# Routing of tokens to experts: once after the dense layer, or per token tile inside its last unit

### What is the reference?

```python
# dense: N, D, E, F = 1536, 512, 4, 1024
p = domain_probs / (domain_probs.sum(-1, keepdims=True) + 1e-09)
for e in range(E):
    h = np.maximum(x @ w1[e], 0.0)
    out += p[:, e:e + 1] * (h @ w2[e])
...
# routed: N, D, E, F = 1536, 512, 8, 1024; x is the dense output
logits = x @ w_gate
e_idx = np.argmax(logits, axis=1)
logits_s = logits - logits.max(-1, keepdims=True)
probs = np.exp(logits_s)
probs /= probs.sum(-1, keepdims=True) + 1e-09
gate_w = probs[np.arange(N), e_idx]
eom = 1.0 / (1.0 + np.exp(-(x @ w_output_gate)))
for e in range(E):
    mask = e_idx == e
    h = np.maximum(x[mask] @ w1[e], 0.0)
    out[mask] = gate_w[mask, None] * eom[mask, e, None] * (h @ w2[e])
```

### Which lines change?

Routing is moved into the last dense unit, tile by tile:

- Each expert gets a fixed region of 12 tiles in `sorted_x` (99 tiles in all, 21 before). The slot of a token is its expert's base plus the running count (`tally`) plus its rank in its own tile, so no total has to be known first. All 99 tiles are filled with empty rows by DMAs set between the loads of the dense weights; the 20 fills of before stood ahead of the dense layer.
- For token tile k, TensorE turns it inside the mixing of tile k + 1, the logits follow, then VectorE's choice (`choose`) and slots (`give_slots`), and GpSimd's scatter of that tile.
- Which tile of `sorted_x` the routed layer reads comes from a table (`row_of`), made after the last tile; ScalarE reads a row number for each load.
- SBUF is laid out anew, so that expert 0's routed weights are loaded and split by GpSimd within the last dense unit, and the load of expert 1's follows there. Before, the second half of them was split by ScalarE and VectorE after the dense layer.

```diff
@@ -58,7 +58,8 @@
     CHUNKS = N // CH
     ROW = DM + 4
     MOST = TT + ER - 1
-    SLOTS = MOST + 2
+    SLOTS = ER * TT + 3
+    AHEAD = MOST + 2
     NO_TOKEN = 1 << 20
...
@@ -424,19 +453,24 @@
         sp.wait_ge(fill_ready, 1)
         for g in range(2, PAIRS):
             next_pair(g)
-        for s in range(SLOTS - 1):
-            sp.dma_start(sorted_tiles[s, :, :], fill[:, :]).then_inc(filled, 16)
+        def fill_slots(at, n):
+            sp.dma_start(sorted_x.rearrange("(s p) r -> p s r", p=P)[:, at:at + n, :],
+                         fill[:, :].unsqueeze(1).to_broadcast([P, n, ROW])).then_inc(filled, 16)
         sp.wait_ge(x_lo, 2 * PAIRS)
         load_half(0, 1)
-        with sp.Fori(1, E) as e:
+        fill_slots(ER * TT, 2)
+        fill_slots(0, TT)
+        fill_slots(TT, TT)
+        for e in range(1, E):
             for hf in range(2):
                 sp.wait_ge(w_split, e * 2 + hf - 1)
                 load_half(e, hf)
+                fill_slots((2 * e + hf) * TT, TT)
...
         sp.wait_ge(w_split, 2 * E)
         load_routed(0, True)
-        sp.wait_ge(wr0_lo, DT)
-        with sp.Fori(1, ER) as e:
+        sp.wait_ge(wr0_lo, PARTS)
+        load_routed(1, True)
+        with sp.Fori(2, ER) as e:
             load_routed(e)
     @block.gpsimd
...
@@ -559,26 +596,36 @@
                 pool.wait_ge(y_ready, TT * (e * 2 + hf - 1))
                 split_half(e, hf)
-        pool.wait_ge(y_ready, 2 * E * TT)
-        for i in range(DT):
+        def split_first(i):
             src, hi, lo = weight_part(0, i)
-            pool.wait_ge(wr1_in[i // 2], 16)
+            pool.wait_ge((wr1_in if i < DT else wr2_in)[i % DT // 2], 16)
             g_.tensor_scalar(hi, src, 1.0, 1.0, ALU.mult, ALU.mult).then_inc(wr0_hi, 1)
-            if i < 2:
-                continue
             pool.wait_ge(wr0_hi, i + 1)
-            if i == 2:
-                pool.wait_ge(logits, TT)
             g_.tensor_tensor(lo, src, hi.bitcast(F32), ALU.subtract).then_inc(wr0_lo, 1)
-        pool.wait_ge(filled, 16 * (SLOTS - 1))
-        pool.wait_ge(out_written, 16)
-        pool.wait_ge(slots_ready, 1)
-        pool.wait_ge(token_ids, 1)
-        for t in range(TT):
+        def scatter(t):
+            pool.wait_ge(slots_ready, t + 1)
             pool.indirect_dma_start(out=sorted_x[:, :], out_offset=bass.IndirectOffsetOnAxis(ap=slot[:, t:t + 1], axis=0),
                                     in_=y1[:, t, :], in_offset=None).then_inc(sorted_out, 16)
+        pool.wait_ge(y_ready, TT * (2 * E - 1))
+        for i in range(DT):
+            split_first(i)
+        pool.wait_ge(filled, 16 * (ER + 1))
+        pool.wait_ge(out_written, 16)
+        pool.wait_ge(token_ids, 1)
+        for t in range(CT):
+            scatter(t)
+        pool.wait_ge(hidden, ((2 * E - 1) * CHUNKS + 2) * FT)
+        for i in range(2):
+            split_first(DT + i)
+        for t in range(CT, 2 * CT):
+            scatter(t)
+        for i in range(2, DT):
+            split_first(DT + i)
+        for t in range(2 * CT, TT):
+            scatter(t)
...
+            a_.activation(x2t[:, t % 2, :], ps[:, 5, :], ACT.Copy).then_inc(x2_copied, 1)
+        def gates(t):
+            act.wait_ge(logits, t + 1)
+            a_.activation(nlgt[:, t, :], ps[:, 7, t * 2 * ER:(t + 1) * 2 * ER], ACT.Copy, scale=-1.0).then_inc(lg_out, 1)
+            act.wait_ge(shifted, t + 1)
+            if t >= 1:
+                act.wait_ge(gates_exp, 2 * t)
+            a_.activation(expd[:, :], nlgt[:, t, 0:ER], ACT.Exp, bias=nmx[:, t:t + 1], scale=-1.0,
+                          accum_out=sums[:, t:t + 1]).then_inc(gates_exp, 1)
+            act.wait_ge(output_gate, t + 1)
+            a_.activation(eo[:, 0, t:t + 1], no[:, t:t + 1], ACT.Exp).then_inc(gates_exp, 1)
         with act.Fori(0, (2 * E - 1) * CHUNKS) as at:
             hidden_hi(at)
-        for c in range(CHUNKS + 1):
-            if c < CHUNKS:
-                hidden_hi((2 * E - 1) * CHUNKS + c)
-            if c > 0:
-                for t in range((c - 1) * CT, c * CT):
-                    copy_x2(t)
-        act.wait_ge(logits, TT)
-        a_.activation(lg[:, :, :], ps[:, 7, 0:TT * 2 * ER].rearrange("p (t e) -> p t e", e=2 * ER), ACT.Copy).then_inc(lg_out, 1)
-        act.wait_ge(lg_out, 1)
-        act.wait_ge(shifted, 1)
-        a_.activation(rt[1][:, :, :], rt[0][:, :, :], ACT.Exp).then_inc(gates_exp, 1)
-        act.wait_ge(output_gate, 1)
-        a_.activation(rs[6][:, :], rs[4][:, :], ACT.Exp, scale=-1.0).then_inc(gates_exp, 1)
+        for c in range(CHUNKS):
+            hidden_hi((2 * E - 1) * CHUNKS + c)
+            for k in range(c * CT, (c + 1) * CT):
+                if k >= 1:
+                    copy_x2(k - 1)
+                    gates(k - 1)
+        copy_x2(TT - 1)
+        gates(TT - 1)
...
@@ -701,10 +756,9 @@
             if not isinstance(s, int):
                 wait_apart(act, xs_turned, s)
                 wait_apart(act, meta_kept, s)
-                rows = sorted_tiles[bass.ds(s, 1), :, :].rearrange("o p r -> (o p) r")
-            else:
-                rows = sorted_tiles[s, :, :]
-            act.dma_start(xs[:, :], rows).then_inc(xs_in, 16)
+            row = act.value_load(row_of[0:1, s:s + 1] if isinstance(s, int) else row_of[0:1, bass.ds(s, 1)],
+                                 min_val=0, max_val=SLOTS - 1)
+            act.dma_start(xs[:, :], sorted_tiles[bass.ds(row, 1), :, :].rearrange("o p r -> (o p) r")).then_inc(xs_in, 16)
...
+        def hidden_low(at):
+            for f in range(FT):
+                dve.wait_ge(h_hi, at * FT + f + 1)
+                v_.scalar_tensor_tensor(out=ht_lo[:, f, :], in0=ps[:, f % 2, 0:CH], scalar=0.0,
+                                        in1=ht_hi[:, f, :].bitcast(F32), op0=ALU.max,
+                                        op1=ALU.subtract).then_inc(h_lo, 1)
+        def add_rows(at, c, e, t):
+            dve.wait_ge(y_ready, at * CT + t + 1)
+            dve.wait_ge(y_added, at * CT + t + 1)
+            k = c * CT + t
+            if isinstance(k, int):
+                row, weight = y1[:, k, 0:DM], pn_flat[:, e * TT + k:e * TT + k + 1]
+            else:
+                row, weight = y1[:, bass.ds(k, 1), 0:DM].rearrange("p o d -> p (o d)"), pn_flat[:, bass.ds(e * TT + k, 1)]
+            v_.scalar_tensor_tensor(out=row, in0=ps[:, 2 + t, :], scalar=weight,
+                                    in1=row, op0=ALU.mult, op1=ALU.add).then_inc(y_added, 1)
+        with dve.Fori(0, 2 * E - 1) as u:
+            with dve.Fori(0, CHUNKS) as c:
+                at = u * CHUNKS + c
+                hidden_low(at)
+                for t in range(CT):
+                    add_rows(at, c, u // 2, t)
+        def choose(k):
+            dve.wait_ge(lg_out, k + 1)
+            v_.tensor_reduce(nmx[:, k:k + 1], nlgt[:, k, 0:ER], AX.X, ALU.min).then_inc(shifted, 1)
+            dve.wait_ge(shifted, k + 1)
+            then(v_.scalar_tensor_tensor(out=firsts[:, k, :], in0=nlgt[:, k, 0:ER], scalar=nmx[:, k:k + 1],
+                                         in1=first_of[:, :], op0=ALU.is_equal, op1=ALU.mult))
+            then(v_.tensor_reduce(first[:, k:k + 1], firsts[:, k, :], AX.X, ALU.max))
+            v_.tensor_scalar(onehot[:, k, :], firsts[:, k, :], first[:, k:k + 1], None, ALU.is_equal).then_inc(chosen, 1)
+            dve.wait_ge(chosen, k + 1)
+            v_.tensor_tensor(tally[:, k + 1, :], tally[:, k, :], onehot[:, k, :], ALU.add).then_inc(tallied, 1)
+            then(v_.tensor_tensor(outgate[:, k, :], nlgt[:, k, ER:2 * ER], onehot[:, k, :], ALU.mult))
+            v_.tensor_reduce(no[:, k:k + 1], outgate[:, k, :], AX.X, ALU.add).then_inc(output_gate, 1)
+            dve.wait_ge(tallied, k + 1)
+        def give_slots(k):
+            dve.wait_ge(ranked, k + 1)
+            v_.tensor_tensor(slots8[:, k, :], ps[:, 6, 0:ER], onehot[:, k, :], ALU.mult).then_inc(slot_read, 1)
+            dve.wait_ge(slot_read, k + 1)
+            then(v_.tensor_reduce(slot_f[:, k:k + 1], slots8[:, k, :], AX.X, ALU.add))
+            v_.tensor_copy(slot[:, k:k + 1], slot_f[:, k:k + 1])
+            dve.wait_ge(gates_exp, 2 * (k + 1))
+            then(v_.tensor_scalar(eo[:, 1, k:k + 1], eo[:, 0, k:k + 1], 1.0, None, ALU.add))
+            then(v_.scalar_tensor_tensor(out=den[:, k:k + 1], in0=sums[:, k:k + 1], scalar=EPS, in1=eo[:, 1, k:k + 1],
+                                         op0=ALU.add, op1=ALU.mult))
+            v_.reciprocal(y1[:, k, DM:DM + 1], den[:, k:k + 1]).then_inc(slots_ready, 1)
+        for c in range(CHUNKS):
+            at = (2 * E - 1) * CHUNKS + c
+            hidden_low(at)
+            for t in range(CT):
+                k = c * CT + t
+                add_rows(at, c, E - 1, t)
+                if k >= 1:
+                    choose(k - 1)
+                if k >= 2:
+                    give_slots(k - 2)
+        choose(TT - 1)
+        give_slots(TT - 2)
+        give_slots(TT - 1)
```

(191 more changed lines are left out.)

8 lines of the change are left out of this document (removed).

### What does the profiler show before the change?

How to read it: one execution, slowest core, us unless ns; L and a number is a source line. 1 busy time by engine, 2 the same in 40 slices (tenths; PEclk the granted TensorE clock), 3 DMA queues, 4 the chain that set the end, 5 groups by cost and what they waited for, 6 DMA issues and landing times.

```text
span 931.6 us, 13751 instructions
## 1 busy us (share of the span) xinstructions
PE 849.1 (91%) x4576; PEld 719.5 (77%) x4577; DVE 342.4 (37%) x778; ACT 265.7 (29%) x563; POOL 207.8 (22%) x204
## 2 busy tenths in 40 slices
PE   5888869999999999999999999999940999999996
PEld 3555549899998999989999898999930777777775
DVE  6565642222222222222222222222261525444861
ACT  3666751111011110101111011111120535454852
POOL 4455575013031040050050050000044000011010
PEclk9999989999999999999999999999975899999999
DMA  9554655002002002001000030000008426255741
GB/s 221 102 113 84 179 207 197 26 1 90 0 0 90 0 0 90 0 17 73 0 0 0 0 148 33 0 1 1 1 12 317 174 86 214 80 181 208 281 132 44
DMA packets 80131, 79.24 MB, mean 85 GB/s; under 512 B 53278, under 2 KB 53278, under 8 KB 80096
## 3 DMA queue, kind: packets, MB, share of 16 engines
q1 hardware_dynamic: 75408, 67.74, 23.6%
q0 software_dynamic: 2240, 6.58, 1.8%
q10 hardware_dynamic: 2448, 4.49, 1.5%
HBM read 66.94 MB, written 12.65 MB: 85 GB/s over the span
## 4 chain that ended last, share of the span: by engine, by line
PE 80%; DVE 4%; ACT 3%; DMA 3%; issue 3%; POOL 3%; ACTq 1%; SPq 1%; POOLq 0%; DVEq 0%
PE ps L1175 29%; PE ps L1187 28%; PE ps L1283 9%; PE ps L1271 6%; PE ps L1077 2%; DMA qk<-in_k_dram 2%; ACT w_hi L697 2%; PE ps L1061 1%; POOL sorted_x L580 1%; PE ps L1260 1%; PE ps L1101 1%; PE ps L1219 1%; PE ps L1087 1%; DVE sc L864 1%; PE ps L1254 1%
## 5 line engine op out<-in xcount | busy, mean ns | idle before, releaser
L667 ACT ACTIVATE ht_hi<-ps 128x384 fp32r<-128x384 f32 x128 | 62.9, 492 | 454.3 <-PE ps L1175 454.3
L1175 PE MATMUL ps<-xt_hi,w_hi 128*128 (+1 forms) x512 | 172.8, 337 | 3.7 <-DVEq L927 3.7
L1175 PE MATMUL ps<-xt_hi,w_lo 128*128 (+1 forms) x512 | 172.4, 337 | 0.0
L1175 PE MATMUL ps<-xt_lo,w_hi 128*128 (+1 forms) x512 | 172.3, 337 | 0.0
L1187 PE MATMUL ps<-w_hi,ht_hi 128*128 128x512 f32 x384 | 150.9, 393 | 0.0
L1187 PE MATMUL ps<-w_lo,ht_hi 128*128 128x512 f32 x384 | 150.5, 392 | 0.0
L1187 PE MATMUL ps<-w_hi,ht_lo 128*128 128x512 f32 x384 | 149.5, 389 | 0.0
L943 DVE SCALAR_TENSOR_TENSOR ht_lo<-ps,ht_hi 128x384 fp32r<-128x384 f32 x128 | 71.4, 558 | 199.8 <-ACT ht_hi L667 199.8
L950 DVE SCALAR_TENSOR_TENSOR y<-ps,pn,y 128x512 f32 x96 | 72.1, 751 | 196.4 <-PE ps L1187 196.4
L1175 PEld LDWEIGHTS ps<-xt_hi,w_hi 128*128 128x128 f32 x512 | 96.8, 189 | 5.3 <-issue 4.1
L1175 PEld LDWEIGHTS ps<-xt_lo,w_hi 128*128 128x128 f32 x512 | 96.8, 189 | 1.1
(11 more groups left out here) (147 smaller groups left out, 1043.5 us busy)
## 6 DMA issues: line engine op xcount, KB each, us to landing
raw<-in_moe_w_dram SPq DMA_DIRECT2D x48, 1024.0 KB, 5.9
sorted_x<-fill SPq DMA_DIRECT2D x20, 258.0 KB, 4.1
xs<-sorted_x ACTq DMA_DIRECT2D x17, 258.0 KB, 2.7
qk<-in_k_dram SPq DMA_DIRECT2D x16, 192.0 KB, 3.6
qk<-in_q_dram SPq DMA_DIRECT2D x16, 192.0 KB, 3.9
v_own<-in_v_dram SPq DMA_DIRECT2D x16, 192.0 KB, 2.8
v_near<-in_v_dram SPq DMA_DIRECT2D x16, 120.0 KB, 2.8
v_near<-in_v_dram SPq DMA_DIRECT2D x16, 40.0 KB, 3.0
```

The costliest lines, as they stand in the source:

```text
L667: a_.activation(ht_hi[:, f, :], ps[:, f % 2, 0:CH], ACT.Relu).then_inc(h_hi, 1)
L1175: last = t_.matmul(ps[:, f % 2, 0:CH], w[hf][:, d, fc], x[:, xc], start=(d == 0 and z == 0), stop=(d == DT - 1 and z == 2))
```

### What were the times without the change?

| | before |
|---|---|
| median of 3 runs | 934.69 us |
| profiled execution, its own time | 933.28 us |
| span in the trace | 931.6 us |
| TensorE (PE) busy, matmuls | 849.1 us, 91% |
| VectorE (DVE) busy | 342.4 us, 37% |
| ScalarE (ACT) busy | 265.7 us, 29% |
| GpSimd (POOL) busy | 207.8 us, 22% |
| share of the chain that ended last | PE 80%, DVE 4%, ACT 3%, DMA 3%, issue 3%, POOL 3% |

### What was predicted before the run?

The prediction took TensorE to bound the dense layer and something else only the 45.0 us hole after it. It summed 934.7 - 25 (gap) + 6 (given back) to about 915 us, between 906 and 924.

### What happened to the run time?

Run time went down by 1.6%.

The changed kernel takes 919.41 us (median of 4 runs, 919.16 to 920.36) against 933.57 us before (median of 4, 932.1 to 937.32): a ratio of 0.9839, 95% interval 0.982 to 0.9858, or 14.2 us less. The fall of 1.6% is clear of the noise, but the whole interval lies short of 2%. The forecast was 915 us, between 906 and 924.

What follows compares the result with a forecast made beforehand.

Steps and rivals of the forecast that it cites:

- The gain in the gap: Between last dense mixing and first routed matmul: 45.0 us shrink to about 20 us, so 25 us are saved.
- The landing of the last scatter: In the gap, behind the last tile: at most 6.7 us, estimated 4, since weight loads no longer share the queues.
- The row numbers: In the routed layer: the row numbers that ScalarE reads have slack; no cost was put on them.
- What is given back in the last unit: In the last dense unit: 6 us lost, from VectorE's delays and GpSimd contention (5) and added small matmuls (1).
- the delay of VectorE at chunk ends: Last dense unit: short operations delay low parts 1 to 2 us three times; with waits on GpSimd, 5 us.
- the added small work on TensorE: In the last dense unit: the added small matmuls cost 1 us.
- The strongest way to the other side: Last dense unit: VectorE queues behind GpSimd's splits, holding TensorE some 30 us; time near 940 us; chance of slower 0.03.

### Why was the prediction right, and which terms were off?

**The gain in the gap: right, 27.0 us against 25.** The change routes each token tile inside the last unit of the dense layer instead of all after it. The forecast was that the 45.0 us between the last dense mixing and the first routed matmul would shrink to 20; they shrank to 18.0. This is the main cause of the measured outcome. Over half of it, 14.7 us, are the scatters, which now follow each tile within the last unit: in the changed kernel with GpSimd's splits of the second weights moved nearly 5 us later (912.27 us), putting only the twelve scatters behind the layer again gave 925.75 us. Some 9.3 us are the choice and slots: from the last mixing to the first scatter it is 7.6 us, was 16.9. Before, three of VectorE's operations there took 1.9, 1.1 and 2.4 us while GpSimd split weights, and the whole path of argmax, ranks and slots for all tokens stood there.

**The landing of the last scatter: right, a little better.** It was put at 4 us, after 6.7; it is 3.0. That the weight loads of expert 1 were to blame is shown: in that same kernel of 912.27 us, with only that load moved back beside the scatters, the landing takes 7.25 us, the gap is 4.2 us longer and the time 915.29 us. Twelve scatters in a row without the load land in 2.8 us.

**The row numbers: nearly right.** They were given slack in the routed layer, and that layer takes 207.6 us in both profiles. But the first one stands in the gap and costs 0.8 us there, which the forecast left out.

**What is given back in the last unit: the mechanism was right in part, its size was not.** The forecast had 6 us, and it measured 14.1; this is the step that failed, and why the time came out 4 us above the forecast. The miss of 8.1 us would have shown larger but for 2.0 us more won in the gap, 1.2 us of earlier start of the last unit, which the change did not cause, and a median before that was 1.1 us lower with one more run; the last two are luck. Two terms were mis-sized. The first is the delay of VectorE at chunk ends, put at 5 us: it measured 9.4. The forecast laid part of it on the number of short operations, close to 4 us a tile, and so a delay of 1 to 2 us at each of three chunk ends; undisturbed they take 2.3 us a tile (13 operations, 632.92 to 635.21 us), and the runs show nothing of that delay, as the step from chunk to chunk is 8.4 us wherever GpSimd's splits do not meet choice and slots. All of it is two collisions, in which three of VectorE's operations that take their inputs from SBUF alone wait for GpSimd's splits of the second weights. With the splits moved nearly 5 us later and no work changed, both steps fall to 8.42 us and the kernel takes 912.27 us; with, beyond that, a pair of the first-weight splits put at the end of chunk 0, that step grows by 5.4 us and the kernel takes 916.87. And the forecast, which had read such a wait in the trace before (1.92 us in place of 0.26), did not see where the splits would land: GpSimd takes them up as soon as the third and the sixth scatter are out, and that is the chunk's end, the one moment when VectorE goes from choice and slots straight to the low parts that TensorE needs next. The first collision costs 4.2 us more on VectorE (`onehot`, `tally` and `den` take 2.20, 0.96 and 1.61 us against 0.23, 0.16 and 0.16 alone). TensorE idles for 3 us of it and then has a stretch of 2.6 us at a granted clock of 0.50 (1.2 GHz), some 1.5 us more. At the second one 2.6 us are granted 0.72.

By the Trainium skill, "SBUF — State Buffer", section "Who interferes with whom", a VectorE instruction with two inputs in SBUF contends with a GpSimd instruction that reads SBUF, the ports that they share are an exclusive lock, and the order of issue decides which of them blocks. The trace agrees: `tally`, two SBUF inputs, takes 0.96 us instead of 0.16 and ends with GpSimd's operation; `slots`, one input in PSUM, and the reductions keep 0.17 us.

The second term is the added small work on TensorE, put at 1 us: it measured 4.7. The forecast counted small matmuls and left out that turning and logits of two more tiles fall within the unit, in its first chunk, which takes 2.9 us longer. Each of the nine later tiles takes 0.2 us more, about half of it in the mixing, which its turning now cuts in two (1.48 and 1.40 us against 2.77), and the other half at ranks and logits (0.93 us against 0.80). With both collisions gone the unit still takes 81.7 us against 77.1.

**The strongest way to the other side did not happen.** It was that VectorE would queue behind all of GpSimd's eight splits, some 30 us, with the time near 940 us. The four splits of the first weights run beside the hidden units and the first mixing of chunk 0 (600.82 to 614.93 us), where VectorE's operations take one of their inputs from PSUM, and those hidden units keep their 8.34 us.

### What carries over to other kernels?

When work moves off a serial stretch into a busy one, list not only how much each engine has to do there but at which moment: here the same splits cost 9.4 us of the last unit at a chunk's end and nothing there when begun nearly 5 us later. In a gap between two layers, first count what is issued in series and what shares the DMA engines with the last transfer, since here those two were 18 of 27 us. A wait that keeps a helper engine's work away from such a moment costs one line.

### What did the runs show of the hardware that was not expected?

- Which of VectorE's operations wait for GpSimd is finer than two tiles as inputs: `onehot`, one tile of SBUF and a per-partition scalar in SBUF, waited 2.20 us where it takes 0.23, but `eo`, one column of SBUF and constants, took 0.14 us at 645.96 us with a 2.34 us GpSimd operation running. They differ in width too (8 columns and 1), and no run here tells which of the differences counts.
- A scatter of 128 rows lands in about 3 us whether it is the second or the twelfth in a row (3.0 and 2.8 us), and in 7.25 us beside a 4.2 MB load.
- After 3 us in which TensorE idled inside a full unit, the granted clock was 0.50 for the 2.6 us that followed; after an idle stretch of like length at the next chunk it was 0.72 over as long.
